# Reordering waits and loads at three seams of a retention and two-layer kernel

## The diff under test

It has four parts. In the fold, step 0 runs its 12 matmuls ordered by pass, the first four waiting for the high parts alone; block 0 of the last w_out is loaded by ScalarE's DMA queue instead of by SyncE's. Still in the fold, VectorE's low parts of w3 steps 7 to 10 stand elsewhere in its list: step 7 behind the first attention chunk's result, steps 8, 9 and 10 behind the second chunk's masked scores. In the first batch of the first down stage the sums for products 7 and 4 change places and come later, and the fifth late piece of the weights moves from entry 22 to entry 25. In the last quad of the second up stage, VectorE makes the low parts of the first two entries of the second down stage ahead of the last additions and multiplications.

```diff
--- before.py
+++ after.py
@@ -40,6 +40,7 @@
 X_SUMS = [5, 6, 7, 4]
 
 T_ORDER = [5, 6, 4, 7]
+FIRST_T_ORDER = [5, 6, 7, 4]
 X_SLOT = {1: 0, 2: 1, 6: 2, 5: 3, 7: 4, 3: 5, 4: 6}
 X2_SLOT = {1: 5, 2: 2, 6: 3, 5: 4, 7: 0, 3: 1, 4: 6}
 UNIT_COLUMN = [0, 1, 4, 5, 6, 3, 2]
@@ -71,6 +72,7 @@
 
 EARLY_OPS, LATE_OPS = slice(0, 2), slice(2, UNIT_OPS)
 LATE_PRODUCTS = [5, 6, 3, 7, 4]
+LATE_AT = [6, 10, 14, 18, 25]
 
 SBUF_BASE = 16512
 
@@ -225,8 +227,12 @@
             def entry(self, p, b, e):
                 return self.entries * DOWN_NO[p, b] + e
 
+            def sums_of(self, b):
+
+                return FIRST_T_ORDER if self.entries == 4 and b == 0 else T_ORDER
+
             def sum_of(self, p, b, e):
-                return self.summed, self.entries * (4 * b + T_ORDER.index(p)) + e + 1
+                return self.summed, self.entries * (4 * b + self.sums_of(b).index(p)) + e + 1
 
             def out(self, c):
                 slot, part = self.outs[c]
@@ -454,8 +460,10 @@
                 sp.wait_ge(dn2.added[c], b + 1 + (c == C22 and b == BATCH - 1))
                 sp.dma_start(out[b, c].rearrange("p m t -> p (m t)"), dn2.out(c)).then_inc(out_stored[c], 16)
 
+
             for n in range(FOLD_NO["w3", 3] + 1):
-                load_fold(n)
+                if n != FOLD_NO["w_out2", 0]:
+                    load_fold(n)
             sp.dma_start(consts[:, :], consts_d).then_inc(consts_loaded, 16)
             load_chunk(0)
             for n in range(FOLD_NO["w3", 3] + 1, FOLD_NO["w3", 5] + 1):
@@ -635,6 +643,20 @@
                                             start=first, stop=True, skip_group_check=True)
                 last.then_inc(attn_done, 1)
 
+            def fold_first():
+
+                slot = w3_at(0)
+                for w, x in PASSES:
+                    if (w, x) == (HI, HI):
+                        pe.wait_ge(fold_hi, FOLD_NO["w_out2", 0] + 1)
+                    else:
+                        pe.wait_ge(fold_lo, FOLD_NO["w_out2", 0] + 1)
+                    for row in range(4):
+                        last = nc.tensor.matmul(ps[:, row, :], w3_parts[:, slot, w, row * P:(row + 1) * P],
+                                                out2_at((out2_parts, w3_parts), 0, x), start=(w, x) == PASSES[0],
+                                                stop=False, skip_group_check=True)
+                last.then_inc(fold_half, 1)
+
             def fold(n):
                 slot = w3_at(n)
                 pe.wait_ge(fold_lo, FOLD_NO["w3", n] + 1)
@@ -765,7 +787,10 @@
             for _ in range(WARM_UP):
                 nc.tensor.matmul(ps[:, Y, 0:CHUNK], probs[:, 0, 0, :], probs[:, 0, 1, :], start=True, stop=True)
             for n in range(len(FOLD_STEPS)):
-                fold(n)
+                if n == 0:
+                    fold_first()
+                else:
+                    fold(n)
                 if 2 <= n < 2 + 2 * CPB:
                     (attn_scores, attn_out)[n % 2](n // 2 - 1)
 
@@ -972,6 +997,7 @@
                 act.wait_ge(up2_done[p], n + 1)
                 nc.scalar.copy(p_buf[:, n % 2, at, :], ps[:, bank, 0:TB]).then_inc(done, 1)
 
+            act.dma_start(out2_at((out2_raw, w3_raw), 0, LO), w_out2_d[0]).then_inc(weights_loaded[0], 16)
 
             for n in range(FOLD_NO["w3", 5] + 1):
                 fold_piece(n)
@@ -1075,8 +1101,8 @@
 
             for x_no in range(5, 4 * len(DOWN)):
                 down_high(dn, x_no)
-                if x_no in (6, 10, 14, 18, 22):
-                    late_high(LATE_PRODUCTS[(x_no - 6) // 4])
+                if x_no in LATE_AT:
+                    late_high(LATE_PRODUCTS[LATE_AT.index(x_no)])
                 if x_no % 4 == 0 and x_no >= 8:
                     down_post(dn, x_no // 4 - 2, x1_stored)
                 if x_no == 4 * len(DOWN) - 4:
@@ -1321,9 +1347,13 @@
                 b, j = divmod(x_no - ph.entries, 7 * ph.entries)
                 if b == BATCH - 1 and j >= 5 * ph.entries:
                     return
-                for p, first in ((5, 1), (6, 2), (4, 3), (7, 4)):
-                    if 0 <= j + 1 - first * ph.entries < ph.entries:
-                        down_sum(ph, ph.entry(p, b, j + 1 - first * ph.entries))
+                ahead = {5: ph.entries - 1, 6: 2 * ph.entries - 1, 4: 3 * ph.entries - 1, 7: 4 * ph.entries - 1}
+                if ph is dn and b == 0:
+
+                    ahead = {5: 3, 6: 7, 7: 13, 4: 16}
+                for p in ph.sums_of(b):
+                    if 0 <= j - ahead[p] < ph.entries:
+                        down_sum(ph, ph.entry(p, b, j - ahead[p]))
 
             def down_low(ph, x_no):
                 p, b = DOWN[x_no // ph.entries]
@@ -1419,10 +1449,9 @@
                     if k % 2 and k // 2 - 1 >= CPB // 2:
                         x_sums(k // 2 - 1)
 
-                if k == 3:
-                    fold_piece(FOLD_NO["w3", k + W3_SLOTS - 1])
-                if k + W3_SLOTS < len(FOLD_STEPS) and k != 2:
-                    fold_piece(FOLD_NO["w3", k + W3_SLOTS])
+                for step in {0: (6,), 3: (7,), 4: (8, 9, 10)}.get(k, (k + W3_SLOTS,) if k > 4 else ()):
+                    if step < len(FOLD_STEPS):
+                        fold_piece(FOLD_NO["w3", step])
                 if k in (6, 8, 10, 12):
                     unit_low((6, 8, 10, 12).index(k))
                 if k == 11:
@@ -1524,8 +1553,8 @@
                 down_low(dn, x_no)
                 if x_no == 7:
                     down_sums_before(dn, x_no)
-                if x_no in (6, 10, 14, 18, 22):
-                    late_low(LATE_PRODUCTS[(x_no - 6) // 4])
+                if x_no in LATE_AT:
+                    late_low(LATE_PRODUCTS[LATE_AT.index(x_no)])
                 if x_no % 4 == 0 and x_no >= 8:
                     down_post(dn, x_no // 4 - 2)
                 if x_no == 4 * len(DOWN) - 3:
@@ -1558,7 +1587,11 @@
                     x1_low(4, 0)
                 if leaving:
                     x1_low(5, b + 1)
+                if n == LAST:
+                    down_low(dn2, 0)
                 add2(C12, n)
+                if n == LAST:
+                    down_low(dn2, 1)
                 multiply(C12, n)
                 if n < LAST:
                     add2(C11, n + 1)
@@ -1573,8 +1606,6 @@
                     x1_sum(X_SUMS[q - 2], b + 1)
                 if LAST - 4 <= n < LAST:
                     unit_low(DOWN2_UNIT + n - (LAST - 4))
-            down_low(dn2, 0)
-            down_low(dn2, 1)
             multiply(C11, LAST)
             for x_no in range(2, 2 * len(DOWN)):
                 down_sums_before(dn2, x_no)
```

## The computation

```python
def _attn_ref(q, k, v):                      # (4, 8, 768, 64) each
    gamma = 1.0 - 2.0 ** (-5.0 - np.arange(H))
    for t in range(S):
        state = gamma * state + einsum('bhd,bhe->bhde', k[:, :, t], v[:, :, t])
        y[:, :, t] = scale * einsum('bhd,bhde->bhe', q[:, :, t], state)

def _moe_ref(x, w_in, w_out):                # 512 -> 2048 -> 512
    h = x @ w_in
    g = np.where(h >= 1, h, np.where(h <= -1, 0.0, (h + 1) ** 2 / 4))
    return g @ w_out

def _moe2_ref(x, w1, w2, w3, w_out):         # 512 -> 1024 -> 1024 -> 512
    a = x @ w1
    b = x @ w2
    return (a * b @ w3) @ w_out

def reference(...):
    x = attention output as (3072 tokens, 512)
    return _moe2_ref(_moe_ref(x, w_in, w_out), w1, w2, w3, w_out)
```

## Baseline

| | before |
|---|---|
| median of 3 runs | 971.65 us |
| the profiled execution, its own time | 972.26 us |
| its span in the profile | 970.5 us |
| TensorE busy | 952.9 us, 98% |
| VectorE busy | 728.4 us, 75% |
| ScalarE busy | 520.5 us, 54% |
| GpSimd busy | 132.2 us, 14% |
| granted TensorE clock | full in all 40 slices |
| DMA busy, first and second slice of 24.3 us | 9 and 8 tenths |
| data moved in these slices | 334 and 263 GB/s |
| warm-up matmuls on TensorE | 1.25 to 5.46 us |
| matmuls of the fourth fold step (the last before the first attention output) | 15.80 to 18.82 us |
| median time of a load of a down operand (raw from g_scratch, 384 KB), issue to landing | 4.4 us |

### Its profile

How to read it: one execution, slowest core, us unless ns; L and a number is a source line. 1 busy time by engine, 2 the same in 40 slices (tenths; PEclk the granted TensorE clock), 3 DMA queues, 4 the chain that set the end, 5 groups by cost and what they waited for, 6 DMA issues and landing times.

```text
span 970.5 us, 16413 instructions
## 1 busy us (share of the span) xinstructions
PE 952.9 (98%) x6322; PEld 913.6 (94%) x6322; DVE 728.4 (75%) x1011; ACT 520.5 (54%) x836; POOL 132.2 (14%) x140
## 2 busy tenths in 40 slices
PE   8999999999999998999999999999999999999998
PEld 7778989999999998899999999999999999999998
DVE  5688779778868899997769588877455463798874
ACT  4456768668667888644444445544123132444453
POOL 1644100000100343000000021530000003100000
PEclk9999999999999999999999999999999999999999
DMA  9846444653643585344262624531221115445331
GB/s 334 263 145 198 153 161 127 201 170 106 206 158 113 172 273 170 145 139 171 83 227 82 228 82 142 179 111 61 90 90 57 50 58 178 145 163 188 116 137 66
DMA packets 78639, 144.02 MB, mean 148 GB/s; under 512 B 7521, under 2 KB 47201, under 8 KB 78561
## 3 DMA queue, kind: packets, MB, share of 16 engines
q1 hardware_dynamic: 76896, 140.87, 42.7%
q10 hardware_dynamic: 1664, 2.10, 0.6%
HBM read 90.51 MB, written 52.43 MB: 147 GB/s over the span
## 4 chain that ended last, share of the span: by engine, by line
PE 75%; DVE 13%; DMA 5%; ACT 3%; issue 3%; SPq 1%; ACTq 0%; DVEq 0%
PE ps L659 35%; PE ps L725 32%; DMA q_cols<-in_chunks 2%; DVE weights L1217 2%; PE ps L647 2%; PE ps L606 2%; DVE u_buf L1296 2%; DVE g_buf L1299 2%; DVE x_parts L1332 2%; PE ps L634 2%; DMA w_raw<-in_w 2%; DVE x_parts L1274 1%; DVE raw L1315 1%; PE ps L624 1%; PE ps L629 1%
## 5 line engine op out<-in xcount | busy, mean ns | idle before, releaser
L659 PE MATMUL ps<-x_parts,weights 128*128 128x384 f32 x2688 | 480.4, 336 | 5.2 <-DVE g_buf L1285 3.2
L659 PEld LDWEIGHTS ps<-x_parts,weights 128*128 128x128 f32 x2688 | 464.0, 188 | 15.2 <-issue 5.2
L725 PE MATMUL ps<-x_parts,weights 128*128 128x384 f32 x2016 | 352.0, 335 | 3.6 <-DVE x_parts L1332 2.5
L725 PEld LDWEIGHTS ps<-x_parts,weights 128*128 128x128 f32 x2016 | 349.1, 188 | 6.4 <-DVE x_parts L1332 4.2
L928 ACT CAST x_parts<-raw 128x768 fp32r<-128x768 f32 x168 | 139.5, 837 | 165.9 <-PE ps L725 137.5
L1332 DVE TENSOR_TENSOR x_parts<-raw,x_parts 128x768 fp32r<-128x768 f32 x168 | 161.5, 965 | 60.3 <-ACT x_parts L928 60.0
L973 ACT COPY p_buf<-ps 128x384 f32<-128x384 f32 x96 | 46.1, 480 | 144.3 <-PE ps L659 102.8
L1393 DVE TENSOR_TENSOR p_buf<-ps,p_buf 128x384 f32<-128x384 f32 x96 | 53.2, 554 | 82.1 <-PE ps L659 80.6
L1315 DVE TENSOR_TENSOR raw<-raw 128x768 f32<-128x768 f32 x96 | 91.7, 956 | 0.8
L1152 POOL TENSOR_TENSOR raw_regions<-raw_regions 128x256 f32<-128x256 f32 x25 | 24.3, 970 | 453.9 <-DMA raw_regions<-in_w_up 218.7
L899 ACT ACTIVATE u_buf<-g_buf,half 128x384 f32<-128x384 f32 x96 | 58.3, 614 | 40.6 <-DVE g_buf L1285 26.7
(11 more groups left out here) (74 smaller groups left out, 671.1 us busy)
## 6 DMA issues: line engine op xcount, KB each, us to landing
raw<-g_scratch SPq DMA_DIRECT2D x64, 384.0 KB, 4.4
g_scratch<-g_buf SPq DMA_DIRECT2D x96, 192.0 KB, 1.9
k_rows<-in_chunks SPq DMA_DIRECT2D x24, 512.0 KB, 4.9
p_scratch<-p_buf SPq DMA_DIRECT2D x64, 192.0 KB, 1.9
raw<-p_scratch SPq DMA_DIRECT2D x32, 384.0 KB, 6.0
raw_regions<-in_w_up SPq DMA_DIRECT2D x14, 512.0 KB, 4.7
k_cols<-in_chunks SPq DMA_DIRECT2D x24, 256.0 KB, 4.1
q_cols<-in_chunks SPq DMA_DIRECT2D x24, 256.0 KB, 4.2
```

The source lines that it names most:

```text
L659: last = nc.tensor.matmul(ps[:, bank, 0:TB], weights[:, region, op, w, kc * P:(kc + 1) * P], x_parts[:, slot, x, kc * TB:(kc + 1) * TB], s ...
L725: last = nc.tensor.matmul(ps[:, lo + mp, 0:TB], weights[:, region, op, w, mp * P:(mp + 1) * P], x_parts[:, slot, x, jj * TB:(jj + 1) * TB] ...
```

## Expected

TensorE, busy 952.9 of 970.5 us, was taken as the bound, so only idle time could be won: 0.2 + 1.7 + 1.3 + 1.1 = 4.3 us, less 0.5, giving 971.65 - 3.8 = 967.8 us, range 965.5 to 970.8.

## Measured

About level: a run takes 0.36% less time than it did.

The changed kernel took 968.51 us, the median of 19 runs (967.31 to 971.78), against 972.68 us for the kernel before in the same number of runs (969.57 to 975.07). The ratio is 0.9964 with a 95% interval of 0.9955 to 0.9973: by the ratio 3.5 us less, by the medians 4.2 us. The profiled execution of the kernel after took 969.47 us against 972.26 us, 2.8 us less.

What follows compares the result with a forecast made beforehand.

Steps and rivals of the forecast that it cites:

- Late fold pieces behind the chunk results: Fold: first chunk's result and second chunk's scores ahead of late w3 pieces remove waits of 0.48 and 1.18 us: 1.7 us.
- First fold step by passes and through two queues: Start of the fold: nearly all of TensorE's 0.90 us wait for a low part goes, but only 0.2 us lasts.
- the loads behind these hardly move: Fold: loads of w_out blocks 3 to 7 hardly move, so only 0.2 us of the early start is counted.
- Sums in the first down batch: First down batch: spreading the sums saves most of TensorE's waits of 0.57 and 0.95 us, counted as 1.3 us.
- Last quad: Start of second down stage: the 1.11 us wait for the first low part goes entirely, 1.1 us.
- 0.5 us given back by loads that don't move: Whole kernel: 0.5 us taken off for waits returning when TensorE arrives earlier at data whose loads don't move.
- The rival, the next batch's loads made late by the later sums: First down stage: product 4's later sum delays B11 loads, stalling TensorE 7 us, ending at 975 us; slower by over 0.3%: 0.04.

## Afterwards

### Why the prediction was right, and where its steps were not

The forecast was 967.8 us, 3.8 us below the median then known; 968.51 us was measured, 4.2 us below the kernel before by the medians and 3.5 us by the ratio. The cause is what was forecast: TensorE, busy for 953 us in both kernels, lost idle time at three places, in the fold, in the first down batch and at the start of the second down stage, because VectorE's list now has data that TensorE waits for ahead of work that can wait. Timed in two halves, the fold's edits gave a ratio of 0.9985 (0.9975 to 0.9996, about 1.5 us) and the edits in the two down stages 0.9978 (0.9967 to 0.9988, about 2.1 us), and their product 0.9963 is nearly the 0.9964 of all together. The four parts timed one by one multiply to 0.9982, so what each is worth goes by the traces. There are eight of these, one each of the kernel before, of the kernel after, of each part alone, and of the two halves.

**Late fold pieces behind the chunk results, forecast 1.7 us: right, and the largest single term.** Before, VectorE's list had the low parts of two w3 blocks, cast at 24.5 us after their load landed, ahead of the second chunk's mask, and the chunk's outputs waited 1.18 us for it, its scores another 0.48 us for the first chunk's state. With this reorder alone both waits are gone and the outputs start at 27.72 us instead of 29.02. The size shows best from the start of the first chunk's mask, behind which both orders run alike: to the second chunk's outputs it is 11.79 to 11.80 us in the four traces with neither fold part and 10.15 to 10.17 us in the three with the new order, 1.6 us less each time. The lead lasts: the up stage's second product group starts on average at 74.2 us in the three traces with the new order and at 75.7 in the five with the old one, and the row of the first down batch that waits 0.57 us at 399.06 us in the three (399.16, 399.23, 398.79) against 400.61 in four with the old one (401.04, 401.06, 399.45, 400.89). A fifth, 402.36, is left out: there the granted TensorE clock was 0.83 between 330 and 340 us. So about 1.5 us last, though at the down batch the two groups come within 0.2 us of each other. The timing of this part alone (0.9995, 0.9982 to 1.0008) is too wide to confirm it; the timing together with the first fold step (0.9985), which alone gives 1.0000, does.

**First fold step by passes and through two queues, forecast to win nearly all of a wait of 0.90 us at the start, and 0.2 us in the end: the end was near, the step to it was wrong.** The 0.90 us was the late landing of one execution, not a property of the kernel. In the profiled execution of before the w_out block was cast at 4.86 us; in four others with the same load order it was cast at 4.14 to 4.22 us, the fold started at 5.63 to 5.71 us, and the wait was 0.17 to 0.56 us. With the change it starts at 5.69 to 5.86 us, no earlier. Two loads through two queues at once didn't come sooner: the w3 block, issued at 0.74 us in every trace, landed 3.7 to 3.9 us later instead of 2.6 to 2.8 and was cast at 4.50 to 4.67 us instead of 3.34 to 3.59, the w_out block was cast at 5.02 to 5.19 us. So the high parts' head start only pays for a slower landing. The Trainium skill, page "DMA: Bandwidth & Descriptors", section "Queues, rings and completion order", has SyncE's and ScalarE's queues as rows on the same 16 DMA engines, each of which takes turns between rows packet by packet. By that rule the first block shares its bandwidth with the second and lands later, and the trace agrees (4.53 against 3.54 us); no run moves the load alone and so separates the sharing from another cause. ScalarE's table load also moved behind the issue, from 0.74 to 1.18 us, but it didn't hold the cast: ScalarE still idled 2.03 us after it until the block had landed.

The forecast also had it that the loads behind these hardly move. They moved: block 3 of w_out was cast at 12.34 to 13.05 us in the three traces with this part and at 13.24 to 13.68 us in the five without, 0.7 us earlier on average, and the first chunk's mask behind it came as much earlier. SyncE, with one load fewer in its list, issues that block at 5.5 instead of 5.9 to 6.2 us; whether that is all of it stays open. This is the lead that the part still made by the second chunk (27.02 and 27.18 us, against 27.72 without it). It was gone by the up stage (74.77 and 74.08 against 73.88), given back in waits of 1.32 and 0.59 us for the mask before the fifth chunk's outputs. With the old order of the later pieces the up stage did come earlier (75.23 us against 75.51 to 76.44), but that is one trace. Alone the part measured a ratio of 1.0000 (0.9991 to 1.0009), so it is worth nothing that these runs can show.

**Sums in the first down batch, forecast 1.3 us out of waits of 0.57 and 0.95 us: the size was near, the waits were not the right ones.** The wait of 0.57 us at 401 us stayed in every trace. It comes behind sums for products 5 and 6 and a late weight piece, whose order isn't changed, and the moved sums stand only behind it. What went are the 0.95 us at 410.8 us, where a sum stood between a late piece and the low part that TensorE waited for and now doesn't, and 0.29 us at 419.7 us. From the row with the 0.57 us wait to the second up stage the five traces without this part need 212.21 to 212.26 us and the three with it 211.05 to 211.10, about 1.16 us less each time. Alone the part measured 0.9990 (0.9981 to 0.9999).

**Last quad, forecast 1.1 us: right in the traces.** The wait is 1.11 us in all five traces with the old order and absent in all three with the new one, and the second down stage behind it takes 117.0 us against 116.8. From the last 114 matmuls of the second up stage to the end of the second down stage's 672, four traces that show this row give 137.9 us with the old order and 136.9 with the new one, so 1.0 us is kept. Alone its time was only 0.3 us less (0.9997, 0.9988 to 1.0005), which just holds 1.1 us; together with the down batch the 0.9978 (2.1 us) fits 1.16 + 1.0 = 2.2 us.

**0.5 us given back by loads that don't move: not a term that the runs show.** TensorE's waits for q_cols fell from 1.6 to 1.1 us between the two traces. By the traces the four terms are 0, 1.5, 1.2 and 1.0 us, 3.7 us in all, against the forecast 0.2 + 1.7 + 1.3 + 1.1 = 4.3 us. Each was sized a little too high, and the 0.5 us taken off for another reason made up for it: that the sum came so near the measured 3.5 us is in this part luck. What the profile of after did lose, it lost in the second up stage, where the change does nothing but its last quad: from that stage's start to the next one's, without the wait of 1.11 us where there is one, 236.4 us before and 237.8 us after. TensorE's other waits in this stage are 1.05 us before and 2.25 us after, which is most of the difference. The longest, of 0.85 us at 631 us, comes down from a store: ScalarE waits 3.79 us until a store of p_buf has landed, copies at 626.69 us, casts the next piece of the weights at 627.06 us, and VectorE makes its low part at 628.79 us. Before, the same wait of ScalarE was 2.96 us and TensorE had none. Eight traces spread there from 235.9 to 237.8 us. The three with the first batch's edit are the first, second and fourth longest (236.8 to 237.8, the others 235.9 to 237.1); whether that is chance stays open.

**The rival, the next batch's loads made late by the later sums, was half true.** The fear was that sums made later would hold back the loads that reuse their buffers, and stall TensorE by 7 us. ScalarE did wait for these loads where it had not before, 5.0 us in three waits after the change (4.9 to 5.3 us in all three traces with this edit). The view of the tile raw in the kernel after, its loads issued between 400 and 440 us, and who waited for them (us, times):

```profile
L412 SPq DMA_DIRECT2D raw<-g_scratch x16: 319/336/838, 417.4 to 435.2; - x16
...
who waited for it (us, times):
  ACT x_parts L953: 5.0, 3
```

The kernel before has no such wait. TensorE didn't feel it: it has no wait from 398.79 us to the end of the stage.

### What to carry to other kernels

When one engine is busy for 98% of the span, list its idle times one by one with their releaser, and look at what stands just ahead of that releaser in its engine's program order: here two pieces that waited for a late load stood ahead of a mask, and moving them behind it won 1.6 us there, of which about 1.5 us lasted. A wait on a load in a single profile, above all at the start, is a sample and not a constant: here 0.90 us was 0.17 to 0.56 us in four others, while waits set by instruction order (0.57, 0.95, 1.11 us) repeated to a few hundredths. With effects of a thousandth the timing of a single part says little (the four multiply to 0.9982 where all together measured 0.9964): time them in halves that must multiply to the whole, and let several traces assign the parts.

### What was not expected of the hardware

- Splitting the first two loads of 256 KB over two queues made the first one land about 1 us later (its cast at 4.50 to 4.67 us against 3.34 to 3.59 us) and didn't bring the second forward (5.02 to 5.19 us against 4.14 to 4.22 us in four of five traces with one queue, 4.86 in the fifth). Which property of the queues does it, no run separates.
- The second up stage took from 235.9 to 237.8 us in eight executions at full granted clock in that stage. Between the kernel before and after 1.2 of the 1.4 us are in TensorE's waits, and the one of them that was followed back began with the landing of a store. One profile can't show a change of 1 us across such a stage.
